# First-layer products of both MLPs as pairs of 64-row halves in two interlaced phases

## The edit

In the front runs each matmul of 128 contracted rows becomes two of 64 rows, on the lower and the upper half of the array's rows. The two halves that stand beside each other write different banks: in the first phase of a product rows 0 to 63 go to block 0 and rows 64 to 127 to block 1, in the second (`swapped`) the other way round. The phases of two products are interlaced: first phase of 0, first of 1, second of 0, second of 1, and so with 2 and 3, 4 and 5; the two phases of product 6 follow each other. A new semaphore `half_product` counts first phases. The back runs and the attention stage stay as they are.

```diff
--- before.py
+++ after.py
@@ -48,6 +48,8 @@
 OPERAND = (A, A, A, C, Bb, Dd, A)
 ITEMS = (0, 1, 6, 4, 2, 3, 5)
 SUMMED = (1, 4, 2, 5)
+HALF_ROWS = ((0, 0), (1, 0), (0, 1), (1, 1), (2, 0), (3, 0), (2, 1), (3, 1), (4, 0), (5, 0), (4, 1), (5, 1),
+             (6, 0), (6, 1))
 LAST_BLOCKS = (0, 2, 1, 3)
 SUMS_IN_TURN = [0] + [R1 * t + 1 for t in range(TILES)] + [M1 + R2 * t + 1 for t in range(TILES)]
 
@@ -217,6 +219,7 @@
         hop_hi = sem("hop_hi")
         hop_lo = sem("hop_lo")
         hop_t = sem("hop_t")
+        half_product = sem("half_product")
         product_done = sem("product_done")
         group_done = sem("group_done")
         x_taken = sem("x_taken")
@@ -919,18 +922,23 @@
 
             def front_run(run, m, fresh, front):
 
-                for k in range(7):
-                    banks_free(run, k)
-                    pe.wait_ge(w_lo, 7 * m + k + 1)
-                    if fresh:
-                        pe.wait_ge(front_lo, 7 * front + k + 1)
+                for k, swapped in HALF_ROWS:
+                    if swapped:
+                        pe.wait_ge(half_product, 7 * m + k + 1)
+                    else:
+                        banks_free(run, k)
+                        pe.wait_ge(w_lo, 7 * m + k + 1)
+                        if fresh:
+                            pe.wait_ge(front_lo, 7 * front + k + 1)
                     dst = (X, Z, Y, X, Y, Z, Y)[k]
-                    for u in range(2):
-                        cols = slice(u * P, u * P + P)
-                        for kb in range(2):
-                            mm = three(dst[:, u, :], w_ops[:, k, 0, kb, cols], w_ops[:, k, 1, kb, cols],
-                                       ops[:, k, 0, kb, :], ops[:, k, 1, kb, :], k < 2 and kb == 0)
-                    mm.then_inc(product_done, 1)
+                    for kb, term in product(range(2), range(3)):
+                        for half in range(2):
+                            u, rows = half ^ swapped, slice(D * half, D * half + D)
+                            mm = nc.tensor.matmul(dst[:, u, :], w_ops[rows, k, term // 2, kb, u * P:u * P + P],
+                                                  ops[rows, k, term % 2, kb, :],
+                                                  start=k < 2 and not swapped and kb == 0 and term == 0,
+                                                  stop=swapped == 1 and kb == 1 and term == 2, skip_group_check=True)
+                    mm.then_inc(product_done if swapped else half_product, 1)
 
             def turn_u3():
```

## The computation

```python
def _attn_ref(q, k, v):                      # (4, 8, 768, 64)
    ...
    for t in range(S):
        state = gamma[None, :, None, None] * state + np.einsum('bhd,bhe->bhde', k[:, :, t], v[:, :, t])
        y[:, :, t] = scale * np.einsum('bhd,bhde->bhe', q[:, :, t], state)

def _moe_ref(x, w_in, w_out):                # x 3072x512, w_in 512x2048, w_out 2048x512
    h = np.maximum(x @ w_in, 0.0)
    return (h * h @ w_out).astype(np.float32)

def _moe2_ref(x, w_gate, w_val, w_out, rms_g):   # 512x1536 twice, 1536x512
    rms = np.sqrt(np.mean(x * x, axis=-1, keepdims=True) + 1e-06)
    xn = x / rms * rms_g
    g = xn @ w_gate
    silu = g * (1.0 / (1.0 + np.exp(-g)))
    val = xn @ w_val
    return (silu * val @ w_out).astype(np.float32)
```

## The kernel as it stood

| | |
|---|---|
| time, median | 1062.12 us |
| profiled execution, span | 1060.5 us |
| TensorE (PE) busy | 1050.8 us, 99% |
| weight loads (PEld) busy | 870.1 us, 82% |
| VectorE (DVE) busy | 882.0 us, 83% |
| ScalarE (ACT) busy | 609.2 us, 57% |
| GpSimd (POOL) busy | 331.8 us, 31% |
| mean granted TensorE clock | 1.000 |

### Its profile

One profiled execution on the slowest core, in us unless ns is written; L12 is line 12 of the kernel. 1 busy time (PEld: TensorE's weight loads), 2 busy tenths in 40 slices (PEclk: granted clock), 3 DMA queues, 4 the chain that ended last, 5 costly groups with the idle time before them and its releaser, 6 DMA issues.

```text
span 1060.5 us, 15146 instructions
## 1 busy us (share of the span) xinstructions
PE 1050.8 (99%) x5742; PEld 870.1 (82%) x5742; DVE 882.0 (83%) x935; ACT 609.2 (57%) x879; POOL 331.8 (31%) x244
## 2 busy tenths in 40 slices
PE   8989999999999999999999999999999999999999
PEld 6878888888888888888888888888888888888887
DVE  5887989879779878789899988978886986978696
ACT  4875765557664666654674645556445555544453
POOL 1864550005530015430034554005444102544000
DMA  9999568654438644365642335632225751140456
GB/s 365 414 419 417 206 230 267 214 191 139 179 126 273 216 144 156 139 258 195 221 146 96 119 120 219 217 120 81 60 65 154 261 194 60 46 117 21 138 192 186
DMA packets 82759, 195.74 MB, mean 185 GB/s; under 512 B 30584, under 2 KB 39416, under 8 KB 75648
## 3 DMA queue, kind: packets, MB, share of 16 engines
q1 hardware_dynamic: 76960, 189.74, 51.4%
q10 hardware_dynamic: 5728, 5.04, 1.4%
HBM read 152.17 MB, written 42.48 MB: 184 GB/s over the span
## 4 chain that ended last, share of the span: by engine, by line
PE 96%; DMA 3%; SPq 0%; issue 0%; ACT 0%
PE Y L898 13%; PE Y L900 13%; PE Y L899 13%; PE X L898 9%; PE Z L898 9%; PE Z L900 9%; PE X L899 9%; PE Z L899 9%; PE X L900 9%; DMA qkv_sb<-qkv 3%; PE Z L849 1%; PE X L820 1%; PE Y L820 1%; PE R L873 1%; PE Z L839 1%; PE R L849 0%
## 5 line engine op out<-in xcount | busy, mean ns | idle before, releaser
L743 POOL TENSOR_TENSOR w_ops<-raw_w,w_ops 128x512 fp32r<-128x512 f32 x90 | 127.9, 1421 | 497.1 <-ACT w_ops L1027 497.0
L1091 ACT CAST ops<-hid 128x1024 fp32r<-128x1024 f32 x147 | 154.6, 1054 | 155.6 <-PE Y L900 53.3
L1492 DVE TENSOR_TENSOR ops<-hid,ops 128x1024 fp32r<-128x1024 f32 x147 | 179.9, 1226 | 37.9 <-ACT ops L1091 37.4
L743 POOL TENSOR_TENSOR w_ops<-sums_w,w_ops 128x512 fp32r<-128x512 f32 x120 | 167.4, 1398 | 120.9 <-ACT w_ops L1027 120.3
L898 PE MATMUL Y<-ops,w_ops 128*128 128x512 f32 x360 | 140.1, 389 | 0.0
L900 PE MATMUL Y<-ops,w_ops 128*128 128x512 f32 x360 | 140.1, 389 | 0.0
L899 PE MATMUL Y<-ops,w_ops 128*128 128x512 f32 x360 | 140.1, 389 | 0.0
L1116 ACT ACTIVATE gt<-gt 128x512 f32<-128x512 f32 x72 | 45.1, 633 | 111.7 <-DVE gt L1712 38.9
L898 PE MATMUL Y<-ops 128*128 128x512 f32 (+1 forms) x264 | 100.3, 380 | 0.0
L899 PE MATMUL Y<-ops 128*128 128x512 f32 (+1 forms) x264 | 100.1, 379 | 0.0
L900 PE MATMUL Y<-ops 128*128 128x512 f32 (+1 forms) x264 | 100.1, 379 | 0.0
(11 more groups left out here) (182 smaller groups left out, 2249.4 us busy)
## 6 DMA issues: line engine op xcount, KB each, us to landing
ops<-item_scratch SPq DMA_DIRECT2D x147, 512.0 KB, 3.4
raw_w<-w_f SPq DMA_DIRECT2D x30, 1024.0 KB, 5.2
qkv_sb<-qkv SPq DMA_DIRECT2D x17, 1024.0 KB, 9.6
item_scratch<-hid SPq DMA_DIRECT2D x30, 512.0 KB, 3.3
y_scratch<-hid SPq DMA_DIRECT2D x12, 512.0 KB, 5.8
raw<-y_scratch SPq DMA_DIRECT2D x3, 2048.0 KB, 9.6
raw<-w_b SPq DMA_DIRECT2D x5, 1024.0 KB, 4.9
out<-hid SPq DMA_DIRECT2D x36, 128.0 KB, 5.3
```

The costliest lines, as they stand in the source:

```text
L743: nc.gpsimd.tensor_tensor(w_ops[:, k, 1], front_w_source(m, k), f32(w_ops[:, k, 0]), ALU.subtract).then_inc(w_lo, 1)
L1091: nc.scalar.copy(hop_at(bk, n)[:, 0], hid[:, 2 * g:2 * g + 2, OPERAND[k], :])\
L1492: nc.vector.tensor_tensor(hop[:, 1], hid[:, 2 * g:2 * g + 2, OPERAND[k], :], f32(hop[:, 0]), ALU.subtract).then_inc(own_lo if bk.own_place ...
```

## Forecast, written ahead of the run

TensorE was taken to set the time: 1062 - 33 (gaps gone from the pairs) + 15 (waits from the new order) = 1044 us, range 1027 to 1084; faster by over 2% 0.37, within 2% 0.43, slower by over 2% 0.20.

## Timing with the edit

Slower: a run takes 3.0% more time than it did.

The kernel got slower: 1094.55 us (median of two runs, 1094.18 to 1094.91) against 1062.12 us, a ratio of 1.030 with an interval of 1.027 to 1.033. The profiled execution spans 1093.2 us against 1060.5. The mean granted clock is 1.000 in both, so the clock has no part in it.

A forecast was written before the change was run, and what follows sets the result against it.

The forecast's parts named there:

- 15 us of loss from the new order: Front runs: late copies and additions put 0.5 us in each of 30 runs back on TensorE's path.
- A pair takes 213 ns, and 33 us go away: MLP front runs: halves overlap fully without the 13.2 ns gap of each of 2,520 products, saving 33 us.
- the 52 ns a record: Attention score products: 14 half-row records start within 0.68 us, half of 107 ns, so halves overlap without a gap.
- Loads don't bind: MLP pairs: two weight loads need about 104 ns of the pair's 213.
- The addition takes 1.23 us, so some 0.3 us is lost: Product 6 waits for VectorE's addition after product 4, one 1.28 us phase between; some 0.3 us lost, more with a queue.
- Perhaps 0.1 us lost twice a run: Products 2 and 4 need copies of 0 and 2: 0.2 us to start plus 1.01 us, just enough within 1.28 us.
- The only waits, under 7 us in all, are ahead of the attention stage: TensorE never idles outside the attention stage; its listed waits, under 7 us, come before that stage.
- The strongest other way: Gap stays with each half's array tile, additions come 0.7 us later a run: 1083 us; slower by over 2% given 0.20.

## Review

### Why the prediction was wrong

The forecast was 1044 us; measured were 1094.55, 32.4 us above the kernel before. The forecast had 33 us of gain from the pairs and 15 us of loss from the new order; the gain did not come at all, and the loss was twice as large. The main cause of the longer time is the new order. Interlacing the products leaves one phase of 1.36 us, where a whole product of 2.72 us lay, between a product and the one that needs its copy or sum: with 128-row products in this order, and no halves at all, the kernel took 1083.0 us, 20.3 us more than the 1062.67 beside it. Two smaller parts come on top: taking away the wait of product 6's second phase for its first gave 8.2 us back (1086.33 us), and the halves by themselves, in the order of before and with each half kept in its own bank so that nothing waits, cost 2.7 us (1065.34 us). 20.3 + 8.2 + 2.7 = 31.2 of 32.4 us.

- **"A pair takes 213 ns, and 33 us go away": wrong, and the step that turned the sign.** A pair takes 226.7 ns, as the whole product did. The halves ran beside each other as forecast; the gap stayed. That it would go had been read off the score products of the attention stage, matmuls of 64 rows by 128 columns in two row halves, and this failed twice. They are f32, while the MLPs read their factors as fp32r, and they were never compared with f32 matmuls of 128 rows. And the 52 ns a record came from dividing 0.68 us by 13, though the records come in seven pairs whose halves start together: read so, a pair takes 0.112 us, 5 ns more than its columns. With two front runs of the MLPs read as f32, records of 512 columns started every 429 ns whole and every 429 ns in pairs, a gap of 2.5 ns in both: going to halves took nothing away there, and it took nothing of the 13 ns of fp32r either. The Trainium skill, "TensorE: Matmul & The Clock Gate", section "Back-to-back issue gap", gives N / 2.4 + 2.5 ns for a warm isolated matmul; the f32 records of 512 columns agree once two cycles a column are counted (426.7 + 2.5), the fp32r records, 13.4 ns above 213.3, do not. Why fp32r has the longer gap stays open.
- **"Loads don't bind": right.** The halves alone, with twice the loads, kept 2.72 us a product.
- **"The addition takes 1.23 us, so some 0.3 us is lost": right in place, and in size with some luck.** The phase ahead of product 6 is 0.13 us longer in the first MLP (0.48 in two of its runs) and 0.19 in the second, which is the lateness that was forecast; the start after the wait costs 0.13 to 0.15 us more, and that was in no term. Products 4 and 5 put back one behind the other, with 128-row products, brought 1083.0 down to 1069.56 us; that is the addition, the late freeing of Z in the second run of the second MLP's tiles, and 2.5 us in the back runs, where parts of factors from VectorE came late.
- **"Perhaps 0.1 us lost twice a run" on the copies: too much.** They cost 0.03 to 0.05 us each in the change and some 0.02 with 128-row products, so they just fit, as the same sentence said. What was missed of the order is the first run of all, where products 3 and 5 are now wanted a phase earlier than before and VectorE has not yet split their operands: the phases ahead of them took 2.21 and 2.98 us against 1.36, 2.5 us in all.
- **The wait between the two phases of one product was not in the sum.** The six interlaced products have another's phase between their own; product 6 has none, and its second phase writes the bank that the other half's first phase has just written. The kernel waits there until TensorE has finished the first phase: 0.35 us, 30 times. With products 4 and 5 put back in the changed kernel, 60 more such waits raised the time to 1102.5 us although the addition no longer stopped anything. The Trainium skill, "TensorEngine Tiling (Array Packing)", section "Gotcha 1: PSUM Pressure", says that different row tiles cannot access the same PSUM bank at once; every kernel run here kept them apart, so none shows what would happen.
- **"The only waits, under 7 us in all, are ahead of the attention stage": right in size, not in place.** 5.2 of the 6.7 us stand inside that stage, where scores wait for their loads; nothing of the sum hangs on it.
- **The strongest other way, "1083 us, the gap stays and 0.7 us a run is lost", was the right mechanism with two parts missing.** Lost were 32.4 / 30 = 1.08 us a run. The order alone cost 0.68 us a run, near its 0.7; the wait inside product 6 and the changes of form were not in it. It had been given too small a chance beside a gain that rested on another data type.

### What to carry to other kernels

When a saving rests on a gap between matmuls, compare the same data type in both forms before you book it: row halves that fill the array neither shortened nor lengthened a product here. When records come in pairs that start together, divide their span by the distances between pairs. Interlacing two dependent accumulations halves the time that the other engines have between a result and its use; set that time beside the length of the longest operation plus 0.2 us until it starts (here 1.36 us against 1.23 + 0.21), and count 0.1 us more for each wait that is missed at all. A product in two phases, of which the second waits for the first, needs other work between them, or pays 0.35 us for each.

### What the runs showed of the hardware

- Consecutive fp32r matmuls of 512 columns start every 226.7 ns at 2.4 GHz, f32 records of the same size every 429 ns: 13.4 and 2.5 ns above the columns' own time (the kernel's few fp32r matmuls of 256 columns start every 120 ns, again 13 above theirs). The gap is the same for 128 rows and for two halves of 64 rows beside each other. Pairs of f32 halves with 128 columns start every 112 ns, 5 above theirs.
- A semaphore wait that arrives 0.1 us late costs about twice that: the next matmul lasts 0.50 us instead of 0.39, as its weight load starts with it and not ahead of it, and the one behind starts after 0.34 us instead of 0.23. A wait of TensorE for its own last matmul costs 0.35 to 0.37 us.
- A change between whole matmuls and halves costs some 0.2 us, with no wait that the profile shows: the first weight load of the other form starts 0.31 us after the last matmul of the old one, where otherwise it starts beside it (0.09 us ahead of the first matmul and 0.11 behind it, 11 times in the run with halves alone, which took 2.7 us more than the kernel before).
